# Attention, experts and a cosine layer on one core: fewer zero products, masks waited for by need, reordered scores and transposes, two key loads on a second queue

## The edit

`WARM`, the number of zero products ahead of the first scores, goes from 8 to 5. VectorE waits for four masks ahead of the first part of unit 0, for six ahead of the other two and for all seven ahead of unit 1's maxima, and GpSimd makes the masks in another order; GpSimd's start-up semaphore increments come after the masks. The keys of units 0 and 1 are loaded by ScalarE's queue, the queries by SyncE's, and the first weights (`load_channels(0)`) are issued ahead of unit 2's queries and keys. On VectorE `invert_part(1)` comes ahead of unit 1's first maxima. In `pe_alone` of the last expert the transposes of two chunks are issued together, into two banks in turn. In the attention phase's chunk `FIRST`, the products of output cell 1 move ahead of the scores.

```diff
-WARM = 8
+WARM = 5
...
+FIRST_MASK, SECOND_MASK, ALL_MASKS = 4, 6, 7
...
+        def turn_bank(k):
+            return bank[3] if k < FC - 2 and k % 2 else y_ps[3]
...
         @block.sync
         def _(sp):
+            def load_q(m):
+                sp.dma_start(q_t[:, m, :], q[m, :, 0:TOK]).then_inc(q_in[m], 16)
...
-            load_qk(0)
+            load_q(0)
+            load_q(1)
             sp.sem_inc(w_in_done[STAGE - 1], 16)
-            load_qk(1)
             load_v(0)
+            load_channels(0)
             load_qk(2)
-            load_channels(0)
             load_channels(1)
...
         @block.gpsimd
         def _(pool):
-            pool.sem_inc(w_lo_done, FIRST)
-            pool.sem_inc(s_summed, GROUPS * 4)
-            pool.sem_inc(ex_lo_done, GROUPS * 2)
             nc.gpsimd.memset(mask[:, :, :], 0.0).then_inc(masks, 1)
-            pool.wait_ge(masks, 1)
...
             first_block(0, slice(NONE_FIRST, NONE_FIRST + 1), 1)
-            later_block(0, slice(BOTH, SECOND + 1), 2)
-            later_block(1, slice(NONE_FIRST, BOTH + 1), 4)
+            later_block(1, slice(NONE_FIRST, BOTH + 1), 2)
+            later_block(0, slice(BOTH, SECOND + 1), 4)
             first_block(1, slice(SECOND, SECOND + 1), 6)
-            pool.wait_ge(masks, 7)
+            pool.wait_ge(masks, ALL_MASKS)
...
+            pool.sem_inc(w_lo_done, FIRST)
+            pool.sem_inc(s_summed, GROUPS * 4)
+            pool.sem_inc(ex_lo_done, GROUPS * 2)
...
         @block.scalar
         def _(act):
+            for m in range(2):
+                act.dma_start(k_t[:, m, 0:TOK], k[m, :, 0:TOK]).then_inc(k_in[m], 16)
...
             def next_input_high(k):
-                                     y_ps[3][:, :].rearrange("p (c n) -> p c n", c=DC),
+                                     turn_bank(k)[:, :].rearrange("p (c n) -> p c n", c=DC),
...
-            dve.wait_ge(masks, 7)
-            for t in range(CT):
-                maxima_part(t)
+            dve.wait_ge(masks, FIRST_MASK)
+            maxima_part(0)
+            dve.wait_ge(masks, SECOND_MASK)
+            maxima_part(1)
+            maxima_part(2)
             dve.wait_ge(eps_set, 1)
             invert_part(0)
+            invert_part(1)
+            dve.wait_ge(masks, ALL_MASKS)
             masked_maxima(1, 0)
-            invert_part(1)
             invert_part(2)
...
                         else:
                             down(f - 2, alone(e) * FC + f - 2, tile_taken(e, SECOND_TILE))
-                        if inputs and f >= 2:
-                            turn_input(f - 2)
+                    if inputs and first >= 2:
+                        turn_input(first - 2)
+                        turn_input(first - 1)
...
             def turn_input(k):
-                if k > 0:
+                if k >= FC - 2:
                     pe.wait_ge(x2_lo_done, k)
+                elif k >= 2:
+                    pe.wait_ge(x2_lo_done, k - 1)
                 for c in range(DC):
-                    last = nc.tensor.transpose(y_ps[3][:, chunk(c)], acc[:, k // OC, at:at + P], ident[:, :])
+                    last = nc.tensor.transpose(turn_bank(k)[:, chunk(c)], acc[:, k // OC, at:at + P], ident[:, :])
...
             def pe_turn(e, t, turn, cos=False, last=False, inputs=False):
+                            if inputs and f == 0:
+                                pe.wait_ge(x2_lo_done, FC - 2)
                             up(g, s, e * FC + g, t, after_cos)
...
                 if f == FIRST:
+                    down_cells(f, (1,), -1)
                     scores(m + SCORED)
                     transpose_probs(m, 1)
-                    down_cells(f, (1, 2), -1).then_inc(down_done, 1)
+                    down_cells(f, (2,), -1).then_inc(down_done, 1)
                     outputs(m)
```

More of the change, by code:

```diff
@@ L953, in next_input_low @@
                 cell = (slice(None), slice(None), slice(k * P, (k + 1) * P))
-                nc.vector.tensor_tensor(x_lo[cell], y_ps[3][:, :].rearrange("p (c n) -> p c n", c=DC), x_hi[cell],
+                nc.vector.tensor_tensor(x_lo[cell], turn_bank(k)[:, :].rearrange("p (c n) -> p c n", c=DC), x_hi[cell],
                                         ALU.subtract).then_inc(x2_lo_done, 1)
```

## What the kernel has to compute

```python
scores = scale * np.matmul(q, k.transpose(0, 1, 3, 2))
mask = (rel >= 0) & (rel < window)          # rel = query position - key position
scores = np.where(mask, scores, -1000000000.0)
attn = softmax(scores)                      # the sum gets + 1e-09
x = attn @ v                                # -> (1152 tokens, 512)
for e in range(4):                          # w1: 512 x 1024, w2: 1024 x 512
    out += p[:, e:e + 1] * (np.maximum(x @ w1[e], 0.0) @ w2[e])
h = out @ w_in                              # 512 x 2048
result = (h * np.cos(h)) @ w_out            # 2048 x 512
```

## Where the time went without the edit

| | |
|---|---|
| time, median of 3 (lowest to highest) | 638.91 us (638.78 to 639.15) |
| profiled execution, its own time | 638.61 us |
| its span | 636.6 us |
| PE busy | 629.4 us (99%) |
| PEld, DVE, ACT, POOL busy | 562.4, 301.9, 261.0, 271.7 us |
| PE share of the chain that ended last | 97% |
| DMA moved | 37.25 MB, mean 59 GB/s |
| PE busy in 12 to 20 us, 20 to 60, 60 to 636 | 7.57, 39.60, 573.08 us; so 9.15 of the first 12 us |
| granted PE clock in every stretch | 1.00 |

### One profiled run, no edit

The page is one execution under the profiler, slowest core; times in us unless marked ns, Lnnn a source line. Parts: engine busy times, 40 slices in busy tenths (PEclk is TensorE's granted clock), DMA queues, the critical chain, the costliest instruction groups (busy, mean ns, idle before and its releaser), DMA issues.

```text
span 636.6 us, 10169 instructions
## 1 busy us (share of the span) xinstructions
PE 629.4 (99%) x3658; PEld 562.4 (88%) x3658; DVE 301.9 (47%) x726; ACT 261.0 (41%) x558; POOL 271.7 (43%) x405
## 2 busy tenths in 40 slices
PE   7999999999999999999999999999999999999997
PEld 6877899989899999999998888988999999999996
DVE  5654431215433314432414443426775666766564
ACT  6885312233321223321223321246655467544542
POOL 6892246697710396720396720287000069400000
PEclk9999999999999999999999999999999999999999
DMA  9975000021220021120022220133100012001011
GB/s 271 280 237 187 8 1 0 1 66 67 68 66 1 1 66 66 66 66 0 1 67 66 67 66 1 32 101 100 34 0 1 2 39 94 1 0 49 0 51 50
DMA packets 23432, 37.25 MB, mean 59 GB/s; under 512 B 2784, under 2 KB 16096, under 8 KB 23392
## 3 DMA queue, kind: packets, MB, share of 16 engines
q1 hardware_dynamic: 23392, 36.73, 18.1%
HBM read 34.36 MB, written 2.36 MB: 58 GB/s over the span
## 4 chain that ended last, share of the span: by engine, by line
PE 97%; DVE 1%; DMA 1%; issue 0%; SPq 0%; POOL 0%; ACT 0%; DVEq 0%
PE bank L1270 31%; PE bank L1297 31%; PE bank L1328 16%; PE bank L1314 14%; PE bank L1248 2%; PE bank L1212 1%; PE bank L1237 1%; PE bank L1411 1%; DMA k_t<-in_k 1%; DVE s_sb L878 0%; DVE acc L1058 0%; DVE prob_t L927 0%; PE bank L1221 0%; SPq L322 0%; POOL prob L481 0%
## 5 line engine op out<-in xcount | busy, mean ns | idle before, releaser
L456 POOL TENSOR_TENSOR w_lo<-w_raw,w_hi 128x128 fp32r<-128x128 f32 (+1 forms) x244 | 144.9, 630 | 213.9 <-ACT w_hi L658 212.4
L1270 PE MATMUL bank<-x_hi,w_hi 128*128 128x384 f32 (+1 forms) x384 | 131.3, 342 | 0.0
L1270 PE MATMUL bank<-x_hi,w_lo 128*128 128x384 f32 (+1 forms) x384 | 129.2, 336 | 0.0
L1270 PE MATMUL bank<-x_lo,w_hi 128*128 128x384 f32 (+1 forms) x384 | 128.8, 335 | 0.0
L1297 PE MATMUL bank<-w_hi,hp_hi 128*128 128x512 f32 x288 | 114.8, 399 | 0.1
L1297 PE MATMUL bank<-w_hi,hp_lo 128*128 128x512 f32 x288 | 113.5, 394 | 0.0
L1297 PE MATMUL bank<-w_lo,hp_hi 128*128 128x512 f32 x288 | 112.2, 390 | 0.0
L1011 DVE TENSOR_TENSOR h_raw<-bank,h_raw 128x384 f32<-128x384 f32 x84 | 46.7, 556 | 91.8 <-PE bank L1314 91.7
L1270 PEld LDWEIGHTS bank<-x_hi,w_hi 128*128 128x128 f32 x384 | 72.2, 188 | 2.9 <-issue 0.5
L1270 PEld LDWEIGHTS bank<-x_lo,w_hi 128*128 128x128 f32 x384 | 72.2, 188 | 1.6
L942 DVE SCALAR_TENSOR_TENSOR hp_lo<-bank,hp_hi 128x384 fp32r<-128x384 f32 x48 | 26.5, 556 | 98.5 <-ACT hp_hi L690 57.5
(11 more groups left out here) (112 smaller groups left out, 970.9 us busy)
## 6 DMA issues: line engine op xcount, KB each, us to landing
w_raw<-in_weights SPq DMA_DIRECT2D x43, 512.0 KB, 3.6
q_t<-in_q SPq DMA_DIRECT2D x12, 192.0 KB, 5.3
result<-acc SPq DMA_DIRECT2D x9, 256.0 KB, 2.1
w_raw<-in_weights SPq DMA_DIRECT2D x8, 256.0 KB, 6.0
k_t<-in_k SPq DMA_DIRECT2D x8, 224.0 KB, 5.6
v_w<-in_v SPq DMA_DIRECT2D x4, 384.0 KB, 4.8
v_w<-in_v SPq DMA_DIRECT2D x4, 320.0 KB, 6.2
k_t<-in_k SPq DMA_DIRECT2D x4, 192.0 KB, 4.4
```

The source lines that it names most:

```text
L456: last = nc.gpsimd.tensor_tensor(w_lo[:, f, at:at + part], raw[:, at - begin:at - begin + part], w_hi[:, f, at:at + part], ALU.subtract)
L1270: last = nc.tensor.matmul(ps[:, 0:TOK], w[:, f, chunk(c)], x[:, c, token_cols(t)], start=c == 0 and i == 0, stop=c == DC - 1 and i == 2)
```

## Forecast, written ahead of the run

TensorE, busy 629.4 of 636.6 us, was taken to bound the kernel. 638.9 less 0.7 (front) and 0.3 (transposes) gave 637.9, rounded down to 637.8 us as the first weights move up the queue; range 636.8 to 638.8.

## On the chip

The kernel needs nearly the same time, 0.25% less.

| | before | after |
|---|---|---|
| time, median of 10 (lowest to highest) | 639.07 us (638.78 to 639.60) | 637.34 us (636.88 to 638.28) |
| ratio | | 0.9975, 95% interval 0.9966 to 0.9983 |
| profiled execution, its own time | 638.61 us | 638.28 us |
| its span | 636.6 us | 636.3 us |

The kernel became 1.7 us (0.25%) faster. The times of after lie in two groups with nothing between: seven at 636.88 to 637.50 and three at 638.03 to 638.28. The profiled execution is the highest of the second group. The profiled execution of before is lower than all that were timed beside the later kernels (638.74 at the least). So the two traces must be read by stretches, not by their ends.

What follows compares the result with a forecast made beforehand.

Steps and rivals of the forecast that it cites:

- In the split of the fifth chunk the same products run in another order: 0.: Attention phase's fifth chunk: moving output cell 1's products ahead of the scores only reorders the same products, worth 0.
- Pairing six groups into three saves about 0.3 us.: Last expert's transposes: pairing groups avoids the slower first product (0.32 us against 0.23) after half of them, about 0.3 us.
- The front gives about 0.7 us: Kernel start: fewer zeros, earlier second-unit keys and earlier sums let TensorE start real work about 0.7 us sooner.
- The strongest way to the other side: Start: TensorE idle 3.8 to 4.2 doubles its rate later, queues crowd later loads; costs 1 us, 639.9; slower given 0.05.
- 0.4 for fewer zeros and 0.4 for the second unit's keys and earlier sums: Start: five zero products for eight gain 0.4 us; second scores following at once and normalisations not end to end, another 0.4.
- the second term: Start: with keys near 5.0 and earlier sums, the last two normalisations need not sit end to end behind 8.19; 0.4 us.
- Asking for fewer masks brings nothing.: VectorE's mask waits at the start: masks were not late before, so waiting for fewer gains nothing.

## Afterwards

### Why the prediction was right, and where it was wrong

The forecast was 637.8 us with a range of 636.8 to 638.8; 637.34 was measured. The change fell in the class that was given 0.40 (faster by over 0.2%), not in the one that was given 0.55. Direction and range came out in part by luck: the largest term of the sum, 0.7 us for the start, was too large, and three smaller items, put at 0.3, 0 and nothing at all, gave 1.37.

**The main cause.** Of the 1.7 us, 1.37 come from three places behind the start, in which TensorE, busy 99% of the time, stood still or lost time between instructions. By the traces, products moved into a wait for VectorE give 0.42 us, transposes issued in pairs 0.62, and a late start of VectorE at 163 us that is gone 0.33. They are there in every trace with these edits, whatever its start. The start, which most of the change is about, adds 0.4 us in most executions and loses 0.4 to 0.5 in others. With eight zero products put back the start's gain is gone and the rest is left: 639.05 us less 1.37 is 637.7, and 637.73 was measured. The seven faster executions of the new kernel have a median of 637.28, 0.45 below that; the three others took 638.0 to 638.3.

**"In the split of the fifth chunk the same products run in another order: 0."** Wrong, and avoidable. The waits of TensorE in the trace of before held one of 0.4 us, of the scores for `neg_max` of VectorE; it was the scores in this chunk. Three products of 0.23 us moved ahead of them fill it. That edit alone, in the kernel before, brought the later stages 0.42 us forward.

**"Pairing six groups into three saves about 0.3 us."** The mechanism was right, the term mis-sized: 0.62. What is lost behind a transposing group was read (0.32 us instead of 0.23 to the next product), what is lost ahead was only guessed: 0.16 us ahead of each second group, which had to wait until VectorE had read the group before out of the one bank that all of them used. The second bank removes that too. With the start changed and the transposes left single, this wait grew to 0.29 us in one place.

**"The front gives about 0.7 us", in every execution.** Mis-sized for most, wrong for the rest. The keys came when forecast: the first scores start at 4.22 to 4.42 us (forecast 4.2), and the second follow at once. Five zero products end at 3.7 us, and TensorE then stands 0.5 to 0.7 us. The rate doubled at 4.83 us in one trace, within the first scores, and only at 10.46 in another. There each trace's first record of the clock begins, at full speed (2.4 GHz), and the spacing of like matmuls falls from 0.21 us; the profile's windows read 1.00 ahead of it only for want of a record. In the first, the two units' 48 matmuls took 1.96 us and the first projection product came at 11.62; in the second, 2.84 us and 12.74. With eight zero products the rate doubled at 4.18 to 6.78 us in all five traces. The Trainium skill, in "TensorE: Matmul & The Clock Gate", section "What's actually happening", says that the point at which the clock rises varies, since what decides it isn't reset when the kernel starts. The traces agree: the same sixteen zero records took 3.43 us in one execution and 3.75 in others, and the same instructions of TensorE gave both starts.

**The strongest way to the other side**, an idle TensorE whose rate doubles later for a cost of 1 us, is, by the two traces with an early and a late rate, what parts the groups: three of ten executions lie 0.85 us above the others. There it did not outweigh the rest. It was given 639.9 us. With only the zeros reduced, and the keys left on one queue, eight of eleven executions were slower than any of the kernel before beside them: 640.07 us in the median, and up to 642.67.

**0.4 for fewer zeros and 0.4 for the second unit's keys and earlier sums** (0.8 in all, put at 0.7) was wrong as a sum of separate terms. With eight zeros the queue and the sums were worth nothing that can be seen; with the old queue five zeros cost 1 us; both together win 0.4. The step that failed in the second term is that the last normalisations would move up. Before, the sums of unit 0's second part did stand behind the second unit's maxima. With the order changed that part's normalisation runs earlier, but the last part's comes no sooner after the first exponential: its end lies 3.68 to 3.69 us behind it with the new order, 3.55 and 3.81 with the old. What the second queue buys is that TensorE has no hole between 4 and 7 us. The Trainium skill, in "DMA: Bandwidth & Descriptors", section "Issuing engines are not separate DMA queues", says that transfers from different engines run on the same sixteen DMA engines and interleave, and that a second issuer saves only issue time. The traces agree as far as they go: the second unit's keys were issued at 2.13 us from one queue and by 1.64 from the second, and landed at 6.04 before, while with two queues the second half of the 48 score matmuls had begun by 5.30. The *first* unit's scores began at 4.22 and 4.42 us with two queues and at 3.87 with one, so the first keys seem to have paid for it.

**"Asking for fewer masks brings nothing."** Held here, as far as the traces show: the masks were ready at 4.6 us before and at 4.3 after, and VectorE's first use of them was at 5.24 and 5.30, behind the scores. With five zeros and the keys on one queue it did not hold: the first scores began at 3.87 us, and VectorE's first maxima, at 4.76, waited for GpSimd's masks.

**Left out: where the code lies.** The new start's waits on VectorE took away a wait 160 us later, worth 0.33 us. Two waits that hold nothing up, added to the kernel before, did the same. The Trainium skill, in "Runtime: NRT & Kernel Launch", section "Instruction fetch mechanics", says that each engine's instructions are brought in blocks by DMA while it runs and that this is mostly hidden, but a jump out of the loaded part stalls. The trace agrees that a packet of instructions lies near the place and moves when only VectorE's program is edited; that the wait was a stall for this packet is argued and not shown.

**Not settled.** No execution of the faster group of the new kernel was profiled, so its gain at the start (0.4 us) is known from times alone. The one trace in which the rate doubled early with five zeros, of the kernel with only the start changed, shows 0.7. Why one execution gets the early rise and another, with the same instructions, the late one stays open.

### What to carry to other kernels

On an engine that is busy all the time, every entry in its list of waits is worth its length, however small: look each up and see which reordering puts ready work there; and between two kinds of matmul look at the gap ahead of the switch as well as behind it. Work that only keeps an engine's rate up can be cut back towards the moment the data land, but here that split the executions into two groups, and with a hole in the data behind it it lost a microsecond. A cut and the earlier load it needs are one edit: judged apart, one had the wrong sign here and the other was worth nothing. And judge a start by many executions: one profile can show the exception. Where a view gives the same clock in every stretch and like matmuls are spaced differently, go by the spacing.

### What the runs showed of the hardware

- The start of TensorE differs between executions of one kernel. The same sixteen zero records took 3.43 or 3.75 us, and 24 score matmuls 0.89 us at the full rate and 1.56 at the half one.
- The windows of the profile read a clock of 1.00 all through the start, as the first clock record begins only when the rate has risen: at 4.18 to 6.78 us in five traces with eight zero products, at 4.83, 10.08 and 10.46 in three with five. Start-to-start distances of like matmuls halve at the same places (0.21 to 0.11 us for the zeros).
- With five zero products and a stop of 1.27 us between the two units' scores, TensorE stayed at the half rate from its first matmul at 1.24 us to about 10.1 (24 score matmuls in 1.56 us at 3.87 and at 6.71, six zero records in 1.65 at 8.19); the 24 score matmuls at 12.66 took 0.89.
- Two instructions more in VectorE's program moved a packet of instructions from 164 to 166 us to 157 to 159 us and took a wait of 0.3 us away, without any data depending on them.
